# Fewer side units, their loads ahead of their stores, and a norm packed into two calls

**Profiler page.** The page is one execution under the profiler, slowest core; times in us unless marked ns, Lnnn a source line. Parts: engine busy times, 40 slices in busy tenths (PEclk is TensorE's granted clock), DMA queues, the critical chain, the costliest instruction groups (busy, mean ns, idle before and its releaser), DMA issues.

```text
span 1537.3 us, 19959 instructions
## 1 busy us (share of the span) xinstructions
PE 1478.9 (96%) x7656; PEld 1331.7 (87%) x7656; DVE 1049.6 (68%) x1187; ACT 686.2 (45%) x862; POOL 265.3 (17%) x280
## 2 busy tenths in 40 slices
PE   6999999899999999999989999999999999999998
PEld 5999998778888788789778888888888888889997
DVE  7989874485594594595695687568658756872276
ACT  5656553542543543544443453454345324532342
POOL 6455565463121221210000000000000000000000
PEclk9999999999999999999999999999999999999999
DMA  7787939789889989988758768766876787677766
GB/s 240 244 266 239 281 121 371 260 331 355 322 289 311 379 304 296 375 297 267 272 190 289 252 220 267 258 228 232 261 250 218 257 255 255 205 230 249 249 212 199
DMA packets 138718, 407.26 MB, mean 265 GB/s; under 512 B 13568, under 2 KB 35392, under 8 KB 138624
## 3 DMA queue, kind: packets, MB, share of 16 engines
q1 hardware_dynamic: 123024, 347.00, 66.8%
q0 software_dynamic: 15600, 58.99, 10.4%
HBM read 326.24 MB, written 79.69 MB: 264 GB/s over the span
## 4 chain that ended last, share of the span: by engine, by line
PE 79%; DVE 8%; DMA 8%; issue 2%; ACT 2%; POOL 0%; SPq 0%; DVEq 0%; ACTq 0%
PE ps L1426 26%; PE ps L1428 25%; PE ps L1427 25%; DMA w_ring<-w_scratch_B 3%; DMA side_op<-w2c 2%; DMA w_scratch_B<-w_out 1%; PE ps L1450 1%; DVE x_lo L1034 1%; PE ps L1541 1%; PE ps L1461 1%; DVE o_lo L1275 1%; DVE o_lo L1087 1%; DMA w_ring<-w_scratch_C 0%; DVE w_out L1081 0%; DVE kv L997 0%
## 5 line engine op out<-in xcount | busy, mean ns | idle before, releaser
L1426 PE MATMUL ps<-x_hi,w_ring 128*128 128x462 f32 (+1 forms) x920 | 343.8, 374 | 14.8 <-DMA w_ring<-w_scratch_B 10.0
L1426 PE MATMUL ps<-o_hi,w_ring 128*128 128x462 f32 (+1 forms) x920 | 343.6, 374 | 10.8 <-DVE o_lo L1275 7.1
L1428 PE MATMUL ps<-x_hi,w_ring 128*128 128x462 f32 (+1 forms) x920 | 342.3, 372 | 0.0
L1427 PE MATMUL ps<-o_lo,w_ring 128*128 128x462 f32 (+1 forms) x920 | 342.0, 372 | 0.0
L1428 PE MATMUL ps<-o_hi,w_ring 128*128 128x462 f32 (+1 forms) x920 | 341.7, 371 | 0.0
L1427 PE MATMUL ps<-x_lo,w_ring 128*128 128x462 f32 (+1 forms) x896 | 333.0, 372 | 0.0
L874 ACT CAST o_hi<-h 128x924 fp32r<-128x924 f32 (+1 forms) x189 | 182.0, 963 | 231.3 <-PE ps L1428 214.5
L1275 DVE TENSOR_TENSOR o_lo<-h,o_hi 128x924 fp32r<-128x924 f32 (+1 forms) x189 | 212.0, 1124 | 60.6 <-ACT o_hi L874 60.6
L1426 PEld LDWEIGHTS ps<-x_hi,w_ring 128*128 128x128 f32 x920 | 173.4, 188 | 41.1 <-DVE h L1245 7.4
L1426 PEld LDWEIGHTS ps<-o_hi,w_ring 128*128 128x128 f32 x920 | 173.3, 188 | 38.6 <-issue 18.2
L1427 PEld LDWEIGHTS ps<-o_lo,w_ring 128*128 128x128 f32 x920 | 173.4, 188 | 19.1
(11 more groups left out here) (172 smaller groups left out, 2137.6 us busy)
## 6 DMA issues: line engine op xcount, KB each, us to landing
w_ring<-w_scratch_C SPq DMA_DIRECT2D x280, 512.0 KB, 3.4
w_ring<-w_scratch_B SPq DMA_DIRECT2D x168, 512.0 KB, 5.0
w_scratch_C<-w_out POOLq DMA_DIRECT2D x13, 1792.0 KB, 11.8
w_scratch_B<-w_out POOLq DMA_DIRECT2D x12, 1792.0 KB, 13.3
kt<-kT SPq DMA_DIRECT2D x32, 288.0 KB, 5.8
u_scratch<-u_out SPq DMA_DIRECT2D x32, 288.0 KB, 3.1
qt<-q SPq DMA_DIRECT2D x32, 256.0 KB, 4.9
ke<-k SPq DMA_DIRECT2D x32, 256.0 KB, 5.1
```

The source lines that it names most:

```text
L1426: mm(dst, a_hi, b_hi, start=start, stop=False, skip_group_check=onto)
L1427: mm(dst, a_hi, b_lo, start=False, stop=False, skip_group_check=onto)
L1428: return mm(dst, a_lo, b_hi, start=False, stop=stop, skip_group_check=onto)
```

**Timings so far.**

- median of 3 executions: 1543.15 us (1538.44 to 1544.97)
- profiled execution, its own time: 1539.33 us
- its span: 1537.3 us
- TensorE (PE) busy: 1478.9 us, 96% of the span
- VectorE (DVE) busy: 1049.6 us, 68%
- ScalarE (ACT) busy: 686.2 us, 45%
- GpSimd (POOL) busy: 265.3 us, 17%
- moved by DMA: 407.26 MB, mean 265 GB/s
- mean granted clock of PE: 0.997
- share of the chain that ended last: PE, DVE, DMA: 79%, 8%, 8%

**Reference program.**

```python
def _attn_ref(q, k, v):
    q_s = softmax(q, axis=-1)            # exp of q less its maximum, over its sum + 1e-9
    k_s = softmax(k, axis=2)             # the same over the tokens
    kv = np.einsum('bhsd,bhse->bhde', k_s, v)
    return np.einsum('bhsd,bhde->bhse', q_s, kv)

def _moe_ref(x, w_tok1, w_tok2, w_ch1, w_ch2):        # first mixer
    xt = x.transpose(0, 2, 1)
    h = np.maximum(xt @ w_tok1, 0.0) @ w_tok2
    u = x + h.transpose(0, 2, 1)
    h2 = np.maximum(u @ w_ch1, 0.0) @ w_ch2           # stage B: 512 -> 1536 -> 512
    return u + h2

def _moe2_ref(x, g_ln, w_ch1, w_ch2):                 # second mixer
    mu = np.mean(x, axis=-1, keepdims=True)
    var = np.mean((x - mu) ** 2, axis=-1, keepdims=True)
    xn = (x - mu) / np.sqrt(var + 1e-06) * g_ln       # the norm
    ch = np.maximum(xn @ w_ch1, 0.0) @ w_ch2          # stage C: 512 -> 2048 -> 512
    return x + ch
```

**Change tried.** Stage C forms two side units instead of three, and one more unit inside pos 1 (four entries instead of three). On the DMA queue of SyncE the load of the next side unit goes before the store of the one just made. ScalarE casts a side unit behind the relus of the plain phase and not ahead of them. The norm made during pos 4 is spread over the calls j = 0 and 1 instead of 0, 1 and 2, through a table (`NORM_AT[0]`); the norms of stage C keep their entries (`NORM_AT[1]`). The preparation of x for pos 5 (hi_x, lo_x, sum_x), which stood in the call of pos 4 that mixes out, now stands where the other positions have it, most of it in the last call that mixes in.

```diff
@@ constants
-    AHEAD, PLAIN, SIDE = 1, UNITS["B"], 3
+    AHEAD, PLAIN, SIDE = 1, UNITS["B"], 2
-    HI_AT = ((0, 8, 27), (1, 6, 11, 27), (1, 6, 11, 27), (4,))
+    NORM_AT = (
+        {"sums": (0, 0), "sum": (0, 0), "first high": (0, 1), "first low": (0, 2), "moment 0": (0, 3),
+         "deviation 0": (0, 4), "deviation 1": (0, 4), "deviation 2": (0, 5), "deviation 3": (0, 5),
+         "square 0": (0, 5), "square 1": (0, 5), "square 2": (0, 6), "square 3": (0, 6),
+         "squares 01": (0, 6), "squares 23": (1, 0), "squares": (1, 0), "second high": (1, 0), "second low": (1, 1),
+         "moment 1": (1, 2), "variance": (1, 3), "root": (1, 3), "newton": (1, 4),
+         "scaled 0": (1, 5), "scaled 1": (1, 5), "scaled 2": (1, 6), "scaled 3": (1, 6)},
...
+    HI_AT = ((0, 6, 11, 27), (1, 6, 11, 27), (1, 6, 11, 27), (4,))
@@ block.sync
             def load_side(i):
+                wait(sp, side_lo, 2 * i)
                 src = unit_source("C", UNITS["C"] - SIDE + i)
...
-            store_side(0)
-            load_side(1)
-            store_side(1)
-            load_side(2)
-            store_side(2)
+            for i in range(SIDE):
+                if i + 1 < SIDE:
+                    load_side(i + 1)
+                store_side(i)
@@ block.scalar, plain(n)
                     hi_sums(n + 1)
-                    if n in (0, 3):
-                        hi_side(n // 3)
                     if n == 4:
                         hi_po(0)
                         hi_po(1)
                     if n % 2 == 1:
                         for g in range(1, NC):
                             plain_take(n, g)
+                    if n in (0, 3):
+                        hi_side(n // 3)
                     return
                 r = 2 * (n - HC["B"]) + 2
-                if n == HC["B"]:
-                    hi_side(2)
@@ block.scalar, calls (mixing in, then mixing out)
-                        if last and p < 5 and c.pos + 1 < NX and c.pos != NSG - 1:
+                        if last and p < 5 and c.pos + 1 < NX:
                             hi_x(c.pos + 1, p)
...
-                        if c.pos == NSG - 1:
-                            for p in {2: [0], 3: [1], 4: [2], 5: [3, 4], 9: [5], 10: [6]}.get(n, []):
-                                hi_x(NSG, p)
@@ block.vector, plain(n)
-                if n in (0, 3, 5):
-                    sum_side((0, 3, 5).index(n))
-                if n in (1, 4, 6):
-                    lo_side((1, 4, 6).index(n))
+                if n in (0, 3):
+                    sum_side(n // 3)
+                if n in (1, 4):
+                    lo_side(n // 3)
@@ block.vector, calls
-                split = c.pos + 1 < NX and c.pos != NSG - 1
+                split = c.pos + 1 < NX
...
-                        if c.pos == NSG - 1:
-                            if n == 2:
-                                sum_x(NSG, 0)
-                            for x in {2: [0], 3: [1], 4: [2], 5: [3, 4], 9: [5], 10: [6]}.get(n, []):
-                                lo_x(NSG, x)
-                            if n in (3, 4, 9):
-                                sum_x(NSG, {3: 1, 4: 2, 9: 3}[n])
@@ block.tensor
-                    if NSG - 1 <= c.pos < NX - 1 and (c.j, p) == (0, 4):
-                        moment(c, 0)
-                    if NSG - 1 <= c.pos < NX - 1 and (c.j, p) == (1, 6):
-                        moment(c, 1)
+                    if NSG - 1 <= c.pos < NX - 1:
+                        for n in range(2):
+                            if NORM_AT[c.pos >= NSG]["moment %d" % n] == (c.j, p):
+                                moment(c, n)
```

More of the change, by code:

```diff
@@ L64, in mixer_kernel @@
     ALL_ENTRIES = entries
-    AHEAD, PLAIN, SIDE = 1, UNITS["B"], 3
+    AHEAD, PLAIN, SIDE = 1, UNITS["B"], 2
     ALL_UNITS = PLAIN + UNITS["C"] - SIDE
-    HI_AT = ((0, 8, 27), (1, 6, 11, 27), (1, 6, 11, 27), (4,))
+    NORM_AT = (
[5 more added lines that the diff above has]
+         "scaled 0": (1, 5), "scaled 1": (1, 5), "scaled 2": (1, 6), "scaled 3": (1, 6)},
+        {"sums": (0, 0), "sum": (0, 1), "first high": (0, 2), "first low": (0, 3), "moment 0": (0, 4),
+         "deviation 0": (0, 5), "deviation 1": (0, 6), "deviation 2": (0, 6), "deviation 3": (1, 0),
+         "square 0": (1, 0), "square 1": (1, 0), "square 2": (1, 1), "square 3": (1, 1),
+         "squares 01": (1, 1), "squares 23": (1, 2), "squares": (1, 3), "second high": (1, 4), "second low": (1, 5),
+         "moment 1": (1, 6), "variance": (2, 0), "root": (2, 1), "newton": (2, 2),
+         "scaled 0": (2, 3), "scaled 1": (2, 4), "scaled 2": (2, 5), "scaled 3": (2, 6)})
+    HI_AT = ((0, 6, 11, 27), (1, 6, 11, 27), (1, 6, 11, 27), (4,))
     HI_AT = [s * ENTRIES["B"] + e for s, at in enumerate(HI_AT) for e in at]
@@ L878, in norm @@
                 k = c.pos + 1 - NSG
+                at = lambda name: NORM_AT[k > 0][name] == (c.j, p)
                 n = SIZES[k]
-                if (c.j, p) == (0, 2):
+                if at("first high"):
                     act.wait_ge(sum_made, 6 * k + 3)
                     nc.scalar.copy(s_hi[:, 0:2 * n], ln[:, 2, 0:2 * n]).then_inc(shi_made, 1)
[L883 to L888, removed]
+                for x in [x for x in range(NC) if at("square %d" % x)]:
+                    act.wait_ge(dev_made, NC * k + x + 1)
+                    nc.scalar.activation(ln[:, x, 0:2 * n].rearrange("p (h n) -> p h n", h=2),
+                                         halves(xn, n)[:, x, :, :], ACT.Square).then_inc(sq_made, 1)
+                if at("second high"):
                     act.wait_ge(sum_made, 6 * k + 6)
                     nc.scalar.copy(s_hi[:, 0:2 * n], ln[:, 1, 0:2 * n]).then_inc(shi_made, 1)
-                if (c.j, p) == (2, 1):
+                if at("root"):
                     act.wait_ge(var_made, k + 1)
@@ L926, in _ @@
                             hi_unit(HI_AT[c.e0 + n])
-                        if c.pos + 1 < NX and c.pos != NSG - 1 and n in (c.epp, c.epp + 2):
+                        if c.pos + 1 < NX and n in (c.epp, c.epp + 2):
                             hi_x(c.pos + 1, 5 + (n > c.epp))
-                        if c.pos == NSG - 1:
-                            for p in {2: [0], 3: [1], 4: [2], 5: [3, 4], 9: [5], 10: [6]}.get(n, []):
-                                hi_x(NSG, p)
         @block.vector
@@ L1304, in scaled @@
                                                    op0=ALU.mult, op1=ALU.mult).then_inc(xn_made, 1)
-                if (c.j, p) == (0, 0):
+                if at("sums"):
                     dve.wait_ge(x_in, 64 * (c.pos + 2))
@@ L1312, in norm @@
                     nc.vector.tensor_tensor(l[1], x[2], x[3], ALU.add).then_inc(sum_made, 1)
-                if (c.j, p) == (0, 1):
+                if at("sum"):
                     dve.wait_ge(sum_made, 6 * k + 2)
                     nc.vector.tensor_tensor(l[2], l[0], l[1], ALU.add).then_inc(sum_made, 1)
-                if (c.j, p) == (0, 3):
+                if at("first low"):
                     dve.wait_ge(shi_made, 2 * k + 1)
                     nc.vector.tensor_tensor(lo, l[2], hi, ALU.subtract).then_inc(slo_made, 1)
[L1319 to L1327, removed]
+                for i in range(NC):
+                    if at("deviation %d" % i):
+                        if i == 0:
+                            dve.wait_ge(moment_done, 2 * k + 1)
+                        deviation(i)
+                if at("squares 01"):
                     dve.wait_ge(sq_made, NC * k + 2)
                     nc.vector.tensor_tensor(l[0], l[0], l[1], ALU.add).then_inc(sum_made, 1)
-                if (c.j, p) == (1, 2):
+                if at("squares 23"):
                     dve.wait_ge(sq_made, NC * k + 4)
                     nc.vector.tensor_tensor(l[2], l[2], l[3], ALU.add).then_inc(sum_made, 1)
-                if (c.j, p) == (1, 3):
+                if at("squares"):
                     dve.wait_ge(sum_made, 6 * k + 5)
                     nc.vector.tensor_tensor(l[1], l[0], l[2], ALU.add).then_inc(sum_made, 1)
-                if (c.j, p) == (1, 5):
+                if at("second low"):
                     dve.wait_ge(shi_made, 2 * k + 2)
                     nc.vector.tensor_tensor(lo, l[1], hi, ALU.subtract).then_inc(slo_made, 1)
-                if (c.j, p) == (2, 0):
+                if at("variance"):
                     dve.wait_ge(moment_done, 2 * k + 2)
                     nc.vector.tensor_scalar(l[0], m, EPS_LN, None, ALU.add).then_inc(var_made, 1)
-                if (c.j, p) == (2, 2):
+                if at("newton"):
                     dve.wait_ge(root_made, k + 1)
@@ L1349, in norm @@
                                                    op1=ALU.mult).then_inc(newton, 1)
[L1350 to L1357, removed]
+                for i in range(NC):
+                    if at("scaled %d" % i):
+                        scaled(i)
             for c in CALLS:
```

(2 more changed lines are left out.)

**Outcome.** The kernel now needs 0.78% less time.

The changed kernel takes 1530.70 us, median of 6 (1528.15 to 1533.06), against 1542.88 us, median of 6 (1538.29 to 1548.24), for the kernel before. The ratio is 0.9922 with a 95% interval of 0.9899 to 0.9945: 12.2 us faster. The profiled executions, 1539.33 and 1531.32 us, lie 8 us apart, since that of the kernel before was one of its faster ones. So the traces show where some 8 us come from, and the medians carry the rest.

What follows compares the result with a forecast made beforehand. TensorE, busy for 96% of the span, was taken to bound the kernel, so only its idle time could change. The terms -9.5 (plain phase), +1 (pos 1) and -2.5 (pos 4) gave -11 us: 1532 us, between 1525 and 1540.

Steps and rivals of the forecast that it cites:

- The term of the plain phase: Plain phase: 4.5 us for the relu, 2 for o_lo and 3 from the clock, about 9.5 us of gain.
- the wait that the prediction named: Plain phase: TensorE's 4.5 us wait for a ScalarE relu behind a cast awaiting a load; both new orders remove it.
- The third side unit taken out: Plain phase: its work leaves VectorE before a crowded window, so half of 4.5 us waited for o_lo goes; 2 us gain.
- The 3 us expected from the clock: Plain phase: most of the 4.9 us lost to a lower granted clock comes back, 3 us of gain.
- The unit moved to pos 1: Pos 1: the added unit brings DMA traffic where PE already waits for the ring, 1 us of loss.
- The norm, 2.5 us expected: Pos 4: moving the preparation of x out removes 5.5 us of waits, new waits cost 3 us; 2.5 us gain.
- the new waits: Pos 4: nearly full VectorE calls of mixing in, two at some 33 of 35 us, bring 3 us of waits.
- The strongest rival of the prediction: Packed norm delays banks, costing 15 us; only the relu's 4.5 us returns: 1549 us. Slower by over 0.5%: chance 0.04.

**Why the prediction was right.**

The forecast was 1532 us, 11 us below the kernel before. Measured were 1530.7 us and 12.2 us. The term of the plain phase came out in the trace. The other two were mis-sized in opposite directions, and that the total came so near is luck in part: by the traces the plain phase gave 9.9 us (9.5 expected), pos 1 lost 7.4 (1 expected) and pos 4 gave 5.9 (2.5 expected). The causes, by their size:

**The side load ahead of the side store, about 8 us of gain, the main cause.** In the kernel before, SyncE's queue issued the store of 1792 KB at 250.75 us and the load of the next side unit right behind it. These are its rows in order of time:

```profile
250.75 0.37 SPq L480 DMA_DIRECT2D w_scratch_C<-side_out  x1
251.16 0.57 SPq L475 DMA_DIRECT2D side_op<-w2c  x1
251.78 1.43 SPq L476 DMA_DIRECT2D side_op<-w2c  x1
```

The changed kernel issues the load at the same time, but first:

```profile
251.33 0.56 SPq L491 DMA_DIRECT2D side_op<-w2c  x1
251.93 0.60 SPq L492 DMA_DIRECT2D side_op<-w2c  x1
252.58 28.93 SPq L496 DMA_DIRECT2D w_scratch_C<-side_out  x2
```

The time from issue to landing of the side loads, before and then after:

```profile
DMA to landing us min/median/max: 3.4/13.6/17.2
```

```profile
DMA to landing us min/median/max: 3.3/6.5/8.1
```

VectorE's waits for side_op, 10.9 us before, are gone, and so is PE's wait of 4.5 us for a relu. With the packed norm and three side units, putting the store back ahead of the load cost 7.9 us (1534.1 against 1526.2), and 8.9 us with ScalarE's old order (1535.0 against 1526.1). It was not put back in the changed kernel itself, with its two side units. Only a part of the cost is the wait that the prediction named. With the store first and the cast behind the relus there was no wait for a relu either, and pos 1 began only 1.6 us later than with the load first (357.3 against 355.7 us). Most of the loss came in pos 1, which took 117.5 us instead of 113.1, with 7.2 instead of 3.4 us of waits for the ring or for nothing that the profile shows. The prediction had nothing of this, and the way from the store's place to these waits is open. The Trainium skill says in "DMA: Bandwidth & Descriptors", section "Issuing engines are not separate DMA queues", that all transfers end on the same 16 DMA engines and interleave. The trace does not show the interleaving itself. It shows those 16 engines at a share of 1.00 and 1.01 from 240 to 275 us, where a load and a store stand in one queue. What the order in one queue does under that load is this case's measurement.

**ScalarE's cast behind the relus, nothing.** The prediction gave the 4.5 us of the relu, the longest single wait of the plain phase (it calls it the longest but one), to both orders together. Put ahead of the relus again, the cast cost nothing (1526.1 against 1526.2 us). The relu stood behind the cast, the cast behind the sums, and those behind the load. With the load in time the chain has no length left. With the store first, the cast behind the relus also removed the wait and brought pos 1 forward from 364.1 to 357.3 us, but the median fell by only 0.9 us (1535.0 to 1534.1).

**The third side unit taken out, 2 us expected, about 3 us in the plain phase.** The expectation was that half of PE's 4.5 us of waits for o_lo would go with that unit's work on VectorE. They were 1.1 to 2.5 us in the seven kernels with two side units, and 3.4 to 5.1 in the three with three side units and the load ahead. Pos 1 started at 349.5 to 353.2 us (mean 351.7) in the seven, at 352.9 to 356.6 us (mean 355.0) in the three. The 3 us expected from the clock came out too: it was granted at 1.00, 1.00 and 0.95 in the three windows from 240 to 345 us, instead of 0.98, 0.92 and 0.96, so of 4.9 us some 1.8 are left.

**The unit moved to pos 1, 1 us of loss expected, and this step failed.** The prediction sized it by one wait for the ring of 2.0 us, and that wait stood in pos 4. From pos 1 to 3 the kernel before already had 8.0 us of them in six waits, and the changed kernel had 13.3 us in ten. Two side units with four units in pos 1, instead of three side units with three in pos 1, cost 4.5 us by the medians (1530.7 against 1526.2) and 3.1 us when each is held against the kernel before of its own set of runs. The gain of the plain phase is counted in that. Pos 1 took 121.2 us against 113.8 in the kernel before, by more idle PE (4.1 us) and a lower clock (3.3 us of busy time). It took 117.7 to 121.9 us in the four kernels with two side units and four units made in full in pos 1, and 113.1 to 115.0 us in the three with three side units, three in pos 1 and the load ahead. It was already a stretch with the DMA engines busy for 0.89 of the time. Leaving 480 KB out of the load of one of its four units gave 1526.3 us, and leaving out most of that unit's casts and subtractions 1530.7 us, so the cost goes through the transfers. Whether by their bytes or by when they land is open. Spreading the four units over pos 1 (1529.6 us) or giving one to pos 2 (1531.7 us) did not help clearly. With three units in pos 1 and two on the side, pos 1 still took 120.1 us, so the loss is not the fourth unit's alone. The early start by itself does not explain it either: with three side units and the old norm pos 1 began as early, at 352.9 us, and took 115.0. How much is which was not separated.

**The norm, 2.5 us expected, about 6 measured.** The direction and the mechanism were right: the call of pos 4 that mixes out is freed of the preparation of x, and PE's waits of 5.3 us for o_lo there fell to 0.4. What failed is the size of the new waits, put at 3 us because VectorE was counted at 33 of 35 us in the two packed calls. They were 1.6 us for s_lo and 0.4 for a relu, and VectorE was busy for 23.1 us of the first 35 us of pos 4, where the two packed calls stand. It came near its count only behind them (33.8 of the next 35 us). Put alone into the kernel before, the norm and the preparation gave 6.4 us (1535.0 against 1541.5). With the norm packed but the preparation left where it was, 3.5 us of the gain were lost (1534.2), and the waits for o_lo in pos 4 were back at 4.8 us.

The strongest rival of the prediction, 1549 us through banks held too long by the packed norm, did not come about.

**What to carry to other kernels.**

Where a queue carries both a load that somebody waits for and a store that nobody needs soon, issue the load first. It was worth 8 us here, at a DMA share of 1.00, without any work removed. Follow such a gain to the end of the kernel: an order that started pos 1 some 7 us earlier was worth 0.9 us in the whole, since pos 1 took longer. Before moving work out of a crowded stage, look at what the stage it moves to is short of: the third unit cost some 3 us in the plain phase, and more than that in pos 1, where PE already waited for the ring. The version to keep has three side units with the new orders and the packed norm, at 1526.2 us.

**What the hardware showed.**

At the start of pos 1 of the changed kernel the DMA engines moved 415 and 420 GB/s, well above the 376 GB/s at a share of 1.00 that the kernel before had in its plain phase:

```profile
352.00:362.00 10.00, 8.69 (x42) 7.42 (x40) 4.21 (x4) 4.41 (x4) 1.38 (x2) 1.00 1.02 415
362.00:372.00 10.00, 7.84 (x28) 6.47 (x29) 1.85 (x2) 0.00 (x0) 3.83 (x6) 0.83 1.03 420
```

So a share of 1.00 is not one rate. The change is not the reason: from 360 to 380 us the kernel before moved 418 GB/s. The second window also shows PE idle for 2.16 us and its clock at 0.83. Behind the gap of 2.67 us the matmuls took up to 0.59 us instead of 0.37 and began up to 0.39 us apart instead of 0.21, until 367.3 us. That is some 1.6 us on top of the gap, an estimate from the starts of eleven matmuls:

```profile
363.36 0.45 PE L1423 MATMUL ps<-x_hi,w_ring 128*128 128x462 f32 x1 [2.67 <-issue]
363.64 0.52 PE L1424 MATMUL ps<-x_lo,w_ring 128*128 128x462 f32 x1
363.96 0.59 PE L1425 MATMUL ps<-x_hi,w_ring 128*128 128x462 f32 x1
```

For the rate, the Trainium skill gives a ceiling of 435 GB/s in "DMA: Bandwidth & Descriptors", section "Where 436 GB/s comes from". The 420 GB/s lie under it.

Of GpSimd's fourth set of additions in pos 1 three took 2.40, 1.62 and 1.49 us instead of 0.74, while VectorE ran operations with both inputs in SBUF. Beside the one of 2.40 us VectorE's took their usual 1.12 us. Beside the other two, VectorE's took 1.33 to 1.66 us. And while VectorE ran an addition that reads PSUM (443.04 us), GpSimd's took 0.74. In order of time, GpSimd and then VectorE:

```profile
441.32 2.40 POOL L557 TENSOR_TENSOR w_op<-w_op 128x256 f32<-128x256 f32 x1
443.69 0.74 POOL L558 TENSOR_TENSOR w_op<-w_op 128x256 f32<-128x256 f32 x1
444.38 1.62 POOL L560 TENSOR_TENSOR w_op<-w_op 128x256 f32<-128x256 f32 x1
```

```profile
442.01 1.12 DVE L1276 TENSOR_TENSOR h<-h 128x924 f32<-128x924 f32 x1
443.04 1.12 DVE L1298 TENSOR_TENSOR res<-ps,res 128x924 f32<-128x924 f32 x1
444.07 1.33 DVE L1286 TENSOR_TENSOR o_lo<-h,o_hi 128x924 fp32r<-128x924 f32 x1
445.32 1.66 DVE L1276 TENSOR_TENSOR h<-h 128x924 f32<-128x924 f32 x1
```

The Trainium skill says in "SBUF — State Buffer", section "Who interferes with whom", that VectorE and GpSimd share one pair of ports, as an exclusive lock. The times agree with that, and no run here isolates it.
